# Delta-rule attention, routed experts and a gated layer in one kernel: the copy of the turned rows is moved ahead of U, and the last expert's weights are split inside the expert stage

## What was changed

`copy_rows(c - 3)` moves from behind the stores of Y to ahead of `copy_u(c)` in ScalarE's order. Only 28 weight pieces, those of seven experts, are split beside the attention; the chunks 4, 8, 12 and 16 take one piece where they took two. The four pieces of the last expert are loaded, split and stored by new functions (`load_late`, `split_late`, `store_late`): two ahead of slot 0, one in slot 0 and one in slot 1. Loading and splitting of the final layer's pieces begins two slots later. The first threshold of the slot count is -1, so that every expert has at least one slot, and the loads of weights for slots from 7 on wait for the last expert's stores. The three steps that make the gates move behind the token list in VectorE's order; the other steps of the routing keep their order, with their semaphore values renumbered.

```diff
--- before.py
+++ after.py
@@ -41,7 +41,10 @@
     HW = KD * F
     PC = HW // 2
     HPC = PC // 2
-    NP = 4 * E
+    EA = 7
+    NP = 4 * EA
+    NL = 4 * (E - EA)
+    LB = 3
     NST = 4
     NS = 4
     NW = 2
@@ -142,6 +145,8 @@
             hT = sbm("hT", [P, 2, 2, KF * P], F16)
             ys = sbm("ys", [P, 2, DM])
             f_stage = sbm("f_stage", [P, PW])
+            l_stage = sbm("l_stage", [P, LB, PC])
+            l_parts = sbm("l_parts", [P, LB, 2, PC], F16)
 
 
         xg = sb("xg", [P, 2, BT, DM])
@@ -184,7 +189,9 @@
         in_row_ready = sem("in_row_ready")
         exp_done = sem("exp_done")
         halved = sem("halved")
+        thr_made = sem("thr_made")
         l_copied, slots_ready = sem("l_copied"), sem("slots_ready")
+        gate_step = sem("gate_step")
         gate_ready, pos_ready, token_ready = sem("gate_ready"), sem("pos_ready"), sem("token_ready")
         w_load = [sems("w1_load", NW), sems("w2_load", NW)]
         xs_load, ys_store, f_load = sems("xs_load", 3), sems("ys_store", 2), sem("f_load")
@@ -192,6 +199,8 @@
         l1_mm, h_hi, h_lo = sem("l1_mm"), sem("h_hi"), sem("h_lo")
         l2_mm, y_hi = sem("l2_mm"), sem("y_hi")
         f_hi, f_lo = sem("f_hi"), sem("f_lo")
+        late_load, late_store = sems("late_load", LB), sems("late_store", LB)
+        late_hi, late_lo = sem("late_hi"), sem("late_lo")
 
         xg_first = sems("xg_first", BT)
         xg_load, o_store = sems("xg_load", 2), sems("o_store", 2)
@@ -206,11 +215,17 @@
 
         cut = [0]
         for c in range(NC):
-            cut.append(cut[-1] + (2 if c >= NC - IB or c in range(IB, NC - IB, IB) else 1))
+            cut.append(cut[-1] + (2 if c >= NC - IB else 1))
         low_pieces = lambda c: range(cut[c], cut[c + 1])
         high_pieces = lambda c: range(max(cut[c + 1], NST), cut[c + 2]) if c + 1 < NC else range(0)
 
         all_parts = lambda b: 16 * NS * len(range(b, NP, NST))
+
+
+        LATE_FIRST, LATE = 2, NL - 2
+        late_in = lambda j: range(LATE_FIRST + j, min(LATE_FIRST + j + 1, NL))
+
+        late_of = lambda j, b: len(range(b, 4 * max(min(j, E - 1) + 1 - EA, 0), LB))
 
 
         rows = lambda j: slice(j * C, j * C + C)
@@ -320,6 +335,9 @@
 
 
             def load_weights(j, layer):
+                for b in range(LB if layer == 0 else 0):
+                    if late_of(j, b):
+                        sp.wait_ge(late_store[b], 16 * late_of(j, b))
                 if j >= NW:
                     if layer == 0:
                         sp.wait_ge(l1_mm, 2 * (j - NW) + 2)
@@ -471,7 +489,7 @@
             pe.wait_ge(halved, 2)
             pe.matmul(bank[0][:, 0:NT * E], upper16[:], flat, start=True, stop=True).then_inc(rt_pe, 1)
             pe.matmul(bank[1][:, 0:NT * E], ones16[:], flat, start=True, stop=True).then_inc(rt_pe, 1)
-            pe.wait_ge(rt_dve, 33)
+            pe.wait_ge(rt_dve, 31)
             for i in range(NT):
                 pe.wait_ge(in_row_ready, i + 1)
                 m = pe.matmul(bank[2][:, 0:2 * SLOTS], in_row[:, i], ids[:, i].rearrange("p w j -> p (w j)"), start=i == 0, stop=i == NT - 1)
@@ -637,6 +655,8 @@
                     copy_gram(c - 1 + LEAD)
                 for i in todo[0:1]:
                     convert(i, 0)
+                if c >= 3:
+                    copy_rows(c - 3)
                 copy_u(c)
                 for i in todo[0:1]:
                     convert(i, 1)
@@ -646,8 +666,6 @@
                     copy_s(c)
                 take_y(c)
                 store_y(c)
-                if c >= 3:
-                    copy_rows(c - 3)
                 for i in todo[1:2]:
                     convert(i, 0)
                     convert(i, 1)
@@ -672,15 +690,39 @@
                     act.wait_ge(l1_mm, 2 * (j - 2) + 2)
                 act.mul(xsT[:, j % 2, 0], bank[j % 2][:, 0:DM], SX).then_inc(xs_hi, 1)
 
+            def load_late(i):
+                if i >= LB:
+                    act.wait_ge(late_lo, i - LB + 1)
+                e_, layer, begin = w_piece(NP + i)
+                act.dma_start(l_stage[:, i % LB], (w1, w2)[layer][e_, :, begin:begin + PC]).then_inc(late_load[i % LB], 16)
+
+            def split_late(i):
+                act.wait_ge(late_load[i % LB], 16 * (i // LB + 1))
+                if i >= LB:
+                    act.wait_ge(late_store[i % LB], 16 * (i // LB))
+                act.mul(l_parts[:, i % LB, 0], l_stage[:, i % LB], SW).then_inc(late_hi, 1)
+
+            def store_late(i):
+                act.wait_ge(late_lo, i + 1)
+                e_, layer, begin = w_piece(NP + i)
+                act.dma_start(w16_v[e_, layer][:, :, begin:begin + PC], l_parts[:, i % LB]).then_inc(late_store[i % LB], 16)
+                if i + LB < NL:
+                    load_late(i + LB)
+
 
             act.wait_ge(x_store[0], 16 * HQ * (NC // 2))
             act.wait_ge(x_store[1], 16 * HQ * (NC // 2))
             for i in range(NST):
                 act.wait_ge(parts_store[i], all_parts(i))
             act.wait_ge(l_copied, 2)
-            load_piece(0)
+            for i in range(LB):
+                load_late(i)
             act.wait_ge(rt_dve, 4)
             act.activation(expd[:], shifted[:], ACT.Exp).then_inc(exp_done, 1)
+            for i in range(LATE_FIRST):
+                split_late(i)
+            for i in range(LATE_FIRST):
+                store_late(i)
             cast_x(0)
             for j in range(SLOTS):
                 if j + 1 < SLOTS:
@@ -689,17 +731,22 @@
                     act.wait_ge(l1_mm, 2 * j + h + 1)
                     if j >= 2 and h == 0:
                         act.wait_ge(l2_mm, j - 1)
+                    if h == 0:
+                        for i in late_in(j - 1) if j else ():
+                            store_late(i)
                     act.activation(hT[:, j % 2, 0, h * 512:(h + 1) * 512], bank[2 + h + 2 * (j % 2)][:], ACT.Relu).then_inc(h_hi, 1)
+                for i in late_in(j):
+                    split_late(i)
                 act.wait_ge(l2_mm, j + 1)
                 if j >= 2:
                     act.wait_ge(ys_store[j % 2], 16 * (j // 2))
                 act.mul(ys[:, j % 2], bank[6 + j % 2][:, 0:DM], 1.0 / (SX * SW * SW)).then_inc(y_hi, 1)
                 act.wait_ge(y_hi, j + 1)
                 act.dma_start(ys_dram[j * P:(j + 1) * P], ys[:, j % 2]).then_inc(ys_store[j % 2], 16)
-                if j % 3 == 2 and j // 3 < NFP:
-                    split_piece(j // 3)
-                if j % 3 == 0 and 0 < j // 3 < NFP:
-                    load_piece(j // 3)
+                if j >= LATE and (j - LATE) % 3 == 2 and (j - LATE) // 3 < NFP:
+                    split_piece((j - LATE) // 3)
+                if j >= LATE and (j - LATE) % 3 == 0 and (j - LATE) // 3 < NFP:
+                    load_piece((j - LATE) // 3)
 
 
             def cast_x(n, kd):
@@ -899,7 +946,10 @@
             for i in range(NST):
                 dve.wait_ge(parts_store[i], all_parts(i))
             dve.tensor_scalar(rev[:], iota[:, 0:E], -1.0, float(E), ALU.mult, ALU.add).then_inc(rt_dve, 1)
-            dve.tensor_scalar(thr[:], iota[:, 0:NT], float(P), None, ALU.mult).then_inc(rt_dve, 1)
+            dve.tensor_scalar(thr[:], iota[:, 0:NT], float(P), None, ALU.mult).then_inc(thr_made, 1)
+            dve.wait_ge(thr_made, 1)
+
+            dve.memset(thr[:, 0:1], -1.0).then_inc(rt_dve, 1)
             dve.wait_ge(logits_mm, NT)
             dve.tensor_copy(L[:, HL:].rearrange("p n e -> p (n e)"), turn_bank[:, DM:DM + (NT - HL) * E]).then_inc(l_copied, 1)
             dve.wait_ge(l_copied, 2)
...
             dve.tensor_tensor(onehot[:], first[:], wide(pos[:], TE, 2), ALU.is_equal).then_inc(rt_dve, 1)
-            dve.wait_ge(exp_done, 1)
-            dve.tensor_reduce(gate[:], expd[:], AX_X, ALU.add).then_inc(rt_dve, 1)
-            dve.wait_ge(rt_dve, 8)
-            dve.tensor_scalar(gate[:], gate[:], 1e-9, None, ALU.add).then_inc(rt_dve, 1)
-            dve.wait_ge(rt_dve, 9)
-            dve.reciprocal(gate[:], gate[:]).then_inc(gate_ready, 1)
             dve.wait_ge(rt_pe, 2)
             dve.tensor_copy(tot[:], bank[1][:, 0:NT * E].rearrange("p (n e) -> p e n", n=NT)).then_inc(rt_dve, 1)
...
             dve.scalar_tensor_tensor(out=token_i[:], in0=slot_e[:], scalar=float(P), in1=bank[2][:, SLOTS:2 * SLOTS],
                                      op0=ALU.mult, op1=ALU.add).then_inc(token_ready, 1)
+            dve.wait_ge(exp_done, 1)
+            dve.tensor_reduce(gate[:], expd[:], AX_X, ALU.add).then_inc(gate_step, 1)
+            dve.wait_ge(gate_step, 1)
+            dve.tensor_scalar(gate[:], gate[:], 1e-9, None, ALU.add).then_inc(gate_step, 1)
+            dve.wait_ge(gate_step, 2)
+            dve.reciprocal(gate[:], gate[:]).then_inc(gate_ready, 1)
...
@@ -985,6 +1037,13 @@
                 dve.scalar_tensor_tensor(out=dst[:, 1, at:at + n], in0=f_stage[:, 0:n], scalar=SFW, in1=dst[:, 0, at:at + n],
```

(49 more changed lines are left out.)

## The computation

```python
def _attn_ref(q, k, v, beta):
    B, H, S, D = q.shape                                   # 4, 8, 768, 48
    k_n = k / (np.linalg.norm(k, axis=-1, keepdims=True) + 1e-06)
    state = np.zeros((B, H, D, D), dtype=np.float32)
    y = np.zeros_like(q)
    for t in range(S):
        kt, vt, bt = (k_n[:, :, t], v[:, :, t], beta[:, :, t, None])
        y[:, :, t] = np.einsum('bhd,bhde->bhe', q[:, :, t], state)
        v_old = np.einsum('bhde,bhd->bhe', state, kt)
        state = state + bt[:, :, :, None] * np.einsum('bhd,bhe->bhde', kt, vt - v_old)
    return y

def _moe_ref(x, w_gate, w1, w2):                           # x 3072 x 384, 8 experts, F = 1024
    logits = x @ w_gate
    expert_idx = np.argmax(logits, axis=1)
    probs = np.exp(logits - logits.max(-1, keepdims=True))
    probs /= probs.sum(-1, keepdims=True) + 1e-09
    gate_w = probs[np.arange(N), expert_idx]
    for e in range(E):
        mask = expert_idx == e
        ye = np.maximum(x[mask] @ w1[e], 0.0) @ w2[e]
        out[mask] = gate_w[mask, None] * ye
    return out

def _moe2_ref(x, w_in, w_out):                             # 384 -> 2048 -> 384
    h = x @ w_in
    return ((h / (1.0 + np.exp(-h))) @ w_out)

def reference(...):    # attention, rows in the order (batch, seq), expert layer, final layer
    x = attn_out.transpose(0, 2, 1, 3).reshape(B * S, H * D)
    return _moe2_ref(_moe_ref(x, ...), ...)
```

## The kernel as it stood

| | us |
| --- | --- |
| median of 3 runs | 1052.21 |
| lowest, highest | 1050.24, 1068.12 |
| the profiled execution's own time | 1047.89 |
| its span in the trace | 1045.4 |
| TensorE busy in the span | 896.0 (86%) |
| VectorE busy | 499.4 (48%) |
| ScalarE busy | 329.7 (32%) |
| mean granted TensorE clock | 0.846 |

### One profiled run, no edit

How to read it: one execution, slowest core, us unless ns; L and a number is a source line. 1 busy time by engine, 2 the same in 40 slices (tenths; PEclk the granted TensorE clock), 3 DMA queues, 4 the chain that set the end, 5 groups by cost and what they waited for, 6 DMA issues and landing times.

```text
span 1045.4 us, 30217 instructions
## 1 busy us (share of the span) xinstructions
PE 896.0 (86%) x13019; PEld 630.5 (60%) x13019; DVE 499.4 (48%) x1022; ACT 329.7 (32%) x560; POOL 62.2 (6%) x78
## 2 busy tenths in 40 slices
PE   5367777787776389989999997999999999999998
PEld 4256666676665277767777885444645555464564
DVE  5998998898943522222222221665162441614300
ACT  1224333334343122223322221554152341514300
POOL 1000000000000021001111101210100100000000
PEclk7566666565555589999999999899999999999999
DMA  9578898968697458848878621210100100000000
GB/s 275 155 193 253 262 282 237 275 195 244 178 288 214 166 191 313 310 138 316 314 257 311 219 100 49 66 31 1 54 8 17 46 7 25 1 18 14 8 26 28
DMA packets 109508, 158.97 MB, mean 152 GB/s; under 512 B 24688, under 2 KB 84080, under 8 KB 108992
## 3 DMA queue, kind: packets, MB, share of 16 engines
q1 hardware_dynamic: 86560, 129.12, 38.5%
q10 hardware_dynamic: 19296, 17.11, 5.4%
q0 software_dynamic: 3520, 10.82, 3.6%
HBM read 163.49 MB, written 40.70 MB: 195 GB/s over the span
## 4 chain that ended last, share of the span: by engine, by line
PE 73%; DVE 8%; issue 4%; ACTq 4%; DMA 4%; ACT 4%; SPq 2%; POOL 0%; DVEq 0%
PE kqs_bank L546 12%; PE s_bank L561 12%; PE s_bank L515 11%; PE bank L561 6%; PE bank L546 6%; PE kqs_bank L504 4%; ACTq L609 4%; PE bank L504 3%; PE bank L436 3%; PE bank L397 3%; PE s_bank L408 3%; PE kqs_bank L417 3%; PE bank L372 2%; DMA W<-w_parts 2%; PE bank L426 1%
## 5 line engine op out<-in xcount | busy, mean ns | idle before, releaser
L515 PE MATMUL s_bank<-W,hT 128*128 128x384 f16 x744 | 129.4, 332 | 11.2 <-DVE hT L995 8.6
L546 PE MATMUL kqs_bank<-xT,WI 128*128 128x512 f16 x576 | 132.9, 385 | 1.1 <-DVE xT L1012 1.1
L561 PE MATMUL s_bank<-WO,gT 128*128 128x384 f16 x768 | 126.9, 326 | 0.0
L515 PEld LDWEIGHTS s_bank<-W,hT 128*128 128x128 f16 x744 | 72.3, 99 | 59.0 <-issue 12.4
L561 PEld LDWEIGHTS s_bank<-WO,gT 128*128 128x128 f16 x768 | 75.2, 98 | 49.0
L546 PEld LDWEIGHTS kqs_bank<-xT,WI 128*128 128x128 f16 x576 | 56.2, 99 | 71.7 <-issue 3.5
L1023 DVE TENSOR_TENSOR gT<-g,gT 128x512 f16<-128x512 f32 x96 | 66.5, 692 | 65.7 <-ACT gT L722 65.7
L722 ACT CAST gT<-g 128x512 f16<-128x512 f32 x96 | 59.3, 618 | 83.3 <-DVE g L1021 83.3
L504 PE MATMUL kqs_bank<-xsT,W 128*128 128x128 f16 x1152 | 68.1, 221 | 1.9 <-issue 1.4
L386 PE MATMUL kqs_bank<-S_sb,KQ 48*64 48x48 f32 x1536 | 46.9, 289 | 25.8 <-issue 14.2
L504 PEld LDWEIGHTS kqs_bank<-xsT,W 128*128 128x128 f16 x1152 | 66.7, 99 | 2.8 <-issue 1.6
(11 more groups left out here) (140 smaller groups left out, 1008.8 us busy)
## 6 DMA issues: line engine op xcount, KB each, us to landing
W<-w_parts SPq DMA_DIRECT2D x248, 384.0 KB
stage<-in_w SPq DMA_DIRECT2D x128, 192.0 KB, 3.6
w_parts<-parts SPq DMA_DIRECT2D x128, 192.0 KB, 3.4
KQ<-in_kq SPq DMA_DIRECT2D x48, 192.0 KB, 5.4
KV<-in_kv SPq DMA_DIRECT2D x24, 384.0 KB, 6.9
y_sorted<-ys ACTq DMA_DIRECT2D x31, 192.0 KB, 4.0
x_rows<-Y_sb ACTq DMA_DIRECT2D x96, 48.0 KB, 3.4
x_homes<-x_rows SPq DMA_DIRECT2D x24, 192.0 KB, 4.9
```

What stands on the lines that cost most here:

```text
L515: m = pe.matmul(b[:, 0:DM], hT[:, j % 2, ph, fi * P:(fi + 1) * P], w2h(j % NW, pw)[:, fi, :], start=(fi == 0 and t == 0), stop=(fi == KF - ...
L546: m = pe.matmul(bank[2 + t % 3][:], wi(pw)[:, kd, fi * P:(fi + 1) * P], xT[:, n % 2, px, kd], start=(kd == 0 and i == 0), stop=(kd == KD - ...
L561: m = pe.matmul(bank[5 + t % 3][:, 0:DM], gT[:, n % 2, pg, fi, a * P:(a + 1) * P], wo(pw)[:, fi, :], start=(fi == 0 and i == 0), stop=(fi ...
```

## Timing with the edit

New time over old: 0.987, so faster.

The kernel after takes 1038.57 us (median of 13 runs, 1032.61 to 1048.42) against 1052.21 us for the one before (13 runs, 1045.52 to 1068.12): ratio 0.987, 95% interval 0.9845 to 0.9895, so 13.6 us less. Its profiled execution has a span of 1035.7 us, and that of the kernel before 1045.4 us. The two traces thus differ by 9.7 us only: the profiled execution of the kernel before took 1047.89 us, 4.3 us less than its median.

A forecast was written before the change was run, and what follows sets the result against it. It took the attention chunks to be held by ScalarE issuing four stores before the row copy, with VectorE limiting the gain. 14 + 2 + 0.3 - 3 = 13 us off 1052.2 gave 1039 us, between 1027 and 1050.

The forecast's parts named there:

- The order in ScalarE's queue: Attention chunks: ScalarE issues four stores before copying the turned rows, so logits and solve wait, 21.8 us over the stretch.
- the removed wait: Attention chunks: of TensorE's 21.8 us wait for XT, 14 us gained; part becomes waits for VectorE or state products.
- The four weight pieces fewer beside the attention: Attention chunks: eight low halves fewer, 7.6 us of VectorE work; most only makes room, 2 us counted as gain.
- The late pieces: First two slots: splitting fits idle time, but transfers beside the second slot's weights run up to 6 us late; 3 us lost.
- The final layer's pieces moved two slots on at equal cost: Expert slots: the final layer's pieces move two slots later, with no change in cost.
- Moving the three steps that make the gates off the chain: Routing: taking the gate steps off the chain gives about 0.3 us.
- a way to 1064 us: Strongest opposite case: chunks bound by VectorE at 90% busy give back only 3 us; expert changes in slots lose some 15.

## Afterwards

### Why the prediction was right in its sum, and which of its steps missed

**The order in ScalarE's queue was the cost, and it is the main cause of the gain.** The prediction said that TensorE's logits, and the solve behind them, waited for the copy of the turned rows (XT), which ScalarE made only after it had issued the four stores of Y. With that copy moved ahead of the copy of U and nothing else changed, the kernel took 1038.76 us (ratio 0.9869 to the kernel before), as the whole change does (1038.57 us, 0.987). With everything but that move the kernel took 1057.33 us (ratio 1.004). With the copy moved by one place, ahead of the issue of the four stores and still behind the copy of Y, it took 9.8 us less than the kernel before (1039.51 against 1049.33 us). TensorE's wait for the copied rows, from 90 to 350 us, was 21.8 us before and 3.4 to 3.7 us in the two kernels with only the copy moved, against 25.5 us with it put back. Issuing the four stores takes 2.56 us in the chunk at 251 us of the trace before; one such store (48 KB) holds ScalarE's queue for a median of 0.62 us. That issue, ahead of the copy, is what held the logits.

**Only part of the removed wait reached the end, as the prediction said; its size was about right, and where the rest went was right in part only.** The prediction counted 14 of the 21.8 us of waiting for XT. The chunks became 10.6 us shorter with the copy moved alone (280.4 to 269.8 us from the first to the last copy of Y), and the way from the last copy of Y to the routing's exponentials 1.1 us shorter (15.8 to 14.6), so 11.7 us by the traces and 13.8 us by the ratio of the times (1.31% of 1052.2). The 1.1 us may be chance: three kernels that are alike in this stretch have 14.8, 15.0 and 16.0 us. In the kernel after, the wait for XT fell by 18.2 us, while waits ahead of the solve and of the state's update grew by 12.7 us. The prediction expected part of the gap to become waits for VectorE or for the state products. Part did: in the kernel with the copy moved alone the solve waits 7.0 us for VectorE's residual. In the kernel after only 1.8 of the 12.7 us are of that kind; 4.3 us are waits for ScalarE's copy of U, and 6.5 us have no releaser in the trace. What sets those is open.

**The four weight pieces fewer beside the attention: counted as 2 us of gain, they gave none that can be seen.** This step missed, as far as the traces tell. With the copy moved, the chunks take 269.8 us with the four pieces, and 268.2, 269.6 and 270.4 us in three kernels without them, so less than the counted 2 us, if anything, is left in the mean (269.4 us). From 150 to 250 us VectorE was busy 89.15 of 100 us with the pieces and 85.46 without, so its work did become less, and the room stayed idle; that the chain through the state products, the solve and ScalarE's copies holds the chunks is argued and was not tried. With the copy not moved, the rest of the change made the kernel 0.4% slower, about 4 us, where the prediction's terms for this rest (2 and 0.3 us of gain, 3 us of cost) come to 0.7 us. The late pieces, those of the last expert that are now split where the slots begin, account for 2.5 us of that in the trace; the chunks became 4.2 us longer there, for a reason that stays open, and the slots 3.5 us shorter than in the trace before, in which one set of weights landed late (4.0 us with the slower matmuls behind it).

**The late pieces cost where the slots begin: about 3 us by the prediction, 2.8 us in the trace, but at another transfer.** The prediction expected the second slot's weights to be late. They were not: the second gather of tokens was, because the stores of the first two late pieces and the load of the fourth run beside it, and it stands ahead of the first slot's first layer in TensorE's order. TensorE waited 3.88 us for it (3.81 and 4.02 us in two more kernels with the same order), and from the routing's exponentials to the first slot's output it is 32.8 us (32.0 and 32.5 us in those two) instead of 30.0 us in the kernel with only the copy moved. When these transfers were issued later, that wait fell to 0.72 us and the predicted wait for the second slot's weights appeared, 3.69 us; the kernel then took 1044.53 us. The Trainium skill's page "Trainium Kernel Development and Optimization" says under "Key Constraints" that transfers issued from SyncE, ScalarE and GpSimd all run on the same 16 DMA engines and interleave. The trace agrees: transfers from ScalarE's queue delayed a gather from GpSimd's, at a DMA share of 1.01 and 359 GB/s from 360 to 375 us.

**The final layer's pieces moved two slots on at equal cost.** This held: with their loads and splits back in the slots where the kernel before had them, the kernel took 1037.8 us, within the spread of the kernel after, and the slots 262.7 instead of 261.5 us. The 265.5 us of the trace before do not speak against it, since another kernel with all pieces beside the attention had 262.4 us.

**Moving the three steps that make the gates off the chain was put at 0.3 us, and this was not tried alone.** In the trace the copy of the totals begins 0.96 us after the mask of chosen experts (342.10 and 341.14 us), 1.17 us before (350.64 and 349.47), so about 0.2 us.

**The sum.** The forecast of 1039 us met 1038.57 us, and part of that closeness is luck. The terms were 14 us for the copy, 2 us for the pieces, 0.3 us for the gates and 3 us lost where the slots begin. By the measurements they are 13.8 us, nothing that can be seen, 0.2 us and 2.8 us lost, which come to 11.2 us where 13.6 us were gained. The whole change and the copy alone take the same time within their intervals, so whether the late pieces cost 1 or 3 us in the time is smaller than these runs resolve. The prediction also named a way to 1064 us: chunks that stay bound by VectorE at 90% busy and give back only 3 us, and slots that lose 15 us. Its own rows had VectorE busy 41.48 of 50 us, which is 83%. The chunks were not held by VectorE's work: with all of that work and the moved copy they became 10.6 us shorter, at 89% busy. Nor did the slots lose: their stretch went from 265.5 to 261.5 us.

### What to carry to other kernels

On an in-order engine, look at what stands between a copy and the engine that waits for it: the issue of transfers shows as idle time with no releaser, and yet holds the queue. Here, the issue of four stores, 2.5 us in all, in front of a 0.5 us copy in each chunk cost 0.9 to 1.3% of the kernel, and the cure was one line's place.

A busy engine need not set the step: here work taken off an engine that was busy 84 to 89% of the time gained nothing that could be seen. Transfers moved into a stretch where the DMA engines are already busy (a share of 0.79 from 370 to 385 us before, 1.01 from 360 to 375 us after) are paid there, at whichever transfer the chain needs next; moving them once more only changed which one that was.

### What the runs showed of the hardware

- The issue of one 48 KB store from ScalarE takes 0.56 to 2.0 us of its queue (median 0.62, of 88 stores between 60 and 330 us in the kernel before), and in that trace nothing behind it on ScalarE starts meanwhile.
- A wait of TensorE can cost more than its own length. After 2.27 us without work, 24 matmuls of 128x384 took 5.75 us instead of 4.06 us, with a mean granted clock of 0.70 over those 5.6 us, between its two levels of 1.2 and 2.4 GHz. After the waits of 2.03 us the same matmuls took 4.06 us at 430.9 us (granted clock 1.00) and 5.74 us at 402.3 us (0.70) of the same trace, so the length of the wait alone does not tell which it will be.
- The first copy of Y came at 53.3 us in one trace and at 57.9 us in another of a kernel with the same order of work up to there: single traces differ by 4 us in the start alone, so a term of 2 to 3 us has to be read from its own stretch and not from spans. The chunks of three kernels that are alike in them differ by 2.2 us (268.2 to 270.4 us).
